# Windowed attention in front of two MLPs: key copies at the front of a step, limits loaded alone, sums five wide, splits moved

**Profiler page.** How to read it: one execution, slowest core, us unless ns; L and a number is a source line. 1 busy time by engine, 2 the same in 40 slices (tenths; PEclk the granted TensorE clock), 3 DMA queues, 4 the chain that set the end, 5 groups by cost and what they waited for, 6 DMA issues and landing times.

```text
span 517.8 us, 8513 instructions
## 1 busy us (share of the span) xinstructions
PE 489.3 (95%) x3288; PEld 415.3 (80%) x3288; DVE 260.5 (50%) x690; ACT 142.1 (27%) x362; POOL 184.4 (36%) x271
## 2 busy tenths in 40 slices
PE   5588888899999999999999999999999999999997
PEld 4367666678989898998988888888888888888885
DVE  3567777466867566666254443433433434334331
ACT  1656665434242332424111010021100102101002
POOL 4456777399999402112399900000000000000000
PEclk8578989899999999999999999999999999999999
DMA  2999951006000000036200000002000002000002
GB/s 71 243 245 231 208 177 62 1 1 244 1 2 1 0 2 1 0 91 240 78 0 0 2 0 1 0 1 81 1 0 1 1 0 82 0 1 1 1 0 81
DMA packets 17353, 27.90 MB, mean 54 GB/s; under 512 B 1632, under 2 KB 8352, under 8 KB 17312
## 3 DMA queue, kind: packets, MB, share of 16 engines
q1 hardware_dynamic: 16352, 26.95, 18.8%
q10 hardware_dynamic: 960, 0.39, 0.3%
HBM read 24.20 MB, written 3.15 MB: 53 GB/s over the span
## 4 chain that ended last, share of the span: by engine, by line
PE 82%; DVE 6%; issue 5%; ACT 5%; DMA 1%; POOL 1%; DVEq 0%; ACTq 0%
PE bank L668 25%; PE bank L650 25%; PE bank L554 12%; PE bank L581 11%; ACT pr L697 4%; PE bank L513 3%; PE bank L496 2%; PE bank L479 2%; PE bank L566 2%; DVE den L997 1%; DMA lim_i<-in_n_global 1%; POOL pr L410 1%; DVE stats L1052 1%; DVE solu L1045 1%; ACT eb L777 0%
## 5 line engine op out<-in xcount | busy, mean ns | idle before, releaser
L1132 DVE TENSOR_SCALAR gw<-bank,acol 128x512 f32<-128x512 f32 x48 | 36.0, 750 | 158.8 <-PE bank L650 158.8
L848 ACT ACTIVATE gh<-gw 128x512 fp32r<-128x512 f32 x48 | 30.4, 633 | 216.3 <-DVE gw L1134 216.3
L650 PE MATMUL bank<-xh,w1h 128*128 128x512 f32 x192 | 74.9, 390 | 0.0
L650 PE MATMUL bank<-xl,w1h 128*128 128x512 f32 x192 | 74.7, 389 | 0.0
L650 PE MATMUL bank<-xh,w1l 128*128 128x512 f32 x192 | 74.7, 389 | 0.0
L668 PE MATMUL bank<-w2h,gh 128*128 128x512 f32 x192 | 74.7, 389 | 0.0
L668 PE MATMUL bank<-w2l,gh 128*128 128x512 f32 x192 | 74.7, 389 | 0.0
L668 PE MATMUL bank<-w2h,gl 128*128 128x512 f32 x192 | 74.7, 389 | 0.0
L581 PE MATMUL bank<-lnh,woh 128*128 128x256 f32 x192 | 54.4, 283 | 0.2 <-issue 0.2
L581 PE MATMUL bank<-lnh,wol 128*128 128x256 f32 x192 | 54.3, 283 | 0.0
L581 PE MATMUL bank<-lnl,woh 128*128 128x256 f32 x192 | 54.3, 283 | 0.0
(11 more groups left out here) (101 smaller groups left out, 817.0 us busy)
## 6 DMA issues: line engine op xcount, KB each, us to landing
w_raw<-in_moe_w_in SPq DMA_DIRECT2D x4, 1024.0 KB, 6.7
w_raw<-in_moe_w_out SPq DMA_DIRECT2D x4, 1024.0 KB, 9.6
vw<-in_v SPq DMA_DIRECT2D x8, 384.0 KB
out<-ostg SPq DMA_DIRECT2D x12, 256.0 KB, 2.2
qT<-in_q SPq DMA_DIRECT2D x7, 384.0 KB, 9.4
kT<-in_k SPq DMA_DIRECT2D x7, 384.0 KB, 14.7
wi_raw<-in_moe_w_in SPq DMA_DIRECT2D x4, 512.0 KB, 14.9
wo_raw<-in_moe_w_out SPq DMA_DIRECT2D x4, 512.0 KB, 7.2
```

The lines of the kernel that those rows point to most:

```text
L650: last = nc.tensor.matmul(gps[n % 4], w[:, q, kk, P * c:P * (c + 1)], x, start=(kk == 0 and w is w1h and x is hi), stop=(kk == KD - 1 and ...
L848: nc.scalar.activation(gh[n % GRING][:, :], gw[:, n % 2, :], ACT.Copy).then_inc(gh_ready, 1)
L1132: nc.vector.tensor_scalar(dst, src, 0.0, acol[:, f:f + 1], ALU.min, ALU.mult).then_inc(gneg_done, 1)
```

**Starting point.**

- time, median of 3: 516.75 us (516.73 to 520.03)
- the profiled execution: 519.56 us, span 517.8 us
- TensorE (PE) busy: 489.3 us, 95%
- VectorE (DVE) busy: 260.5 us, 50%
- GpSimd (POOL) busy: 184.4 us, 36%
- ScalarE (ACT) busy: 142.1 us, 27%
- moved by DMA: 27.90 MB, mean 54 GB/s

**Task.**

```python
def _attn_ref(q, k, v, n_global, n_local) -> np.ndarray:
    B, H, S, D = q.shape            # 2, 8, 768, 64; n_global 8, n_local 96
    scale = 1.0 / np.sqrt(D)
    scores = scale * np.matmul(q, k.transpose(0, 1, 3, 2))
    pos = np.arange(S)
    rel = pos[:, None] - pos[None, :]
    is_global = pos[None, :] < int(n_global)
    is_local = (rel >= 0) & (rel < int(n_local))
    keep = is_global | is_local
    dist = np.where(is_global & ~is_local, float(n_local), np.abs(rel).astype(np.float32))
    slopes = 2.0 ** (-8.0 * (np.arange(H, dtype=np.float32) + 1) / H)
    bias = -slopes[:, None, None] * dist[None, :, :]
    scores = np.where(keep, scores + bias[None, :, :, :], -1000000000.0)
    scores = scores - np.max(scores, axis=-1, keepdims=True)
    a = np.exp(scores)
    a = a / (np.sum(a, axis=-1, keepdims=True) + 1e-09)
    return np.matmul(a, v).astype(np.float32)

# first MLP, 512 -> 1024 -> 512: h = x @ w_in; h * softmax(h); layer norm times g_ln; @ w_out
# second MLP, 512 -> 2048 -> 512: h = x @ w1; max(h, 0) + alpha * min(h, 0); @ w2
```

**Modification.**

- glob_keys of the next pair runs ahead of the exponentials of a pair's last step, and no longer behind them.
- The two limits are loaded alone; the queries and keys of the first pair are issued once both have landed.
- VectorE's two register loads of the route come after the first maxima; the biases of the next heads are made in steps 0 to 2 instead of 1, 4 and 7; evac_x and evac_p1 come ahead of the inverses.
- Sums, denominators and inverses are five wide, the fifth being a constant 1.
- The transposes of the first 64 queries of a tile take 84 rows instead of 116; the rest is zeroed once in pT, and the 13 memsets of pr become one.
- The weights of the first MLP are loaded and split earlier, two small vectors later.
- rel_i and far move by 4096 bytes.

```diff
--- before.py
+++ after.py
@@ -43,11 +43,14 @@
 
     LAG_T, LAG_V = 2, 4
     ROWS = (BEFORE[0] + GLOB + P) // 2
+    FIRST_ROWS = WIN // 2
     SHIFT = (BEFORE[0] - BEFORE[1]) // 2
 
     ZEROS = 2 * SHIFT
     PLACE = ZEROS + WIN
     DEEP = 4
+
+    SUMS = 5
     RING = 4
     PR = 6
 
@@ -99,9 +102,9 @@
         g_nmx = small("g_nmx", [P, 1])
         g_sum = small("g_sum", [P, 1])
         nmx = small("nmx", [P, RING, 2])
-        rsum = small("rsum", [P, 2, 4])
-        den = small("den", [P, 4])
-        inv = small("inv", [P, 2, 4])
+        rsum = small("rsum", [P, 2, SUMS])
+        den = small("den", [P, SUMS])
+        inv = small("inv", [P, 2, SUMS])
         gcol = small("gcol", [P, K1])
         acol = small("acol", [P, K2])
         b_nmx = small("b_nmx", [P, 2])
@@ -152,12 +155,12 @@
         qT = at("qT", M2 + 12288, [P, DEEP, S])
         sb = at("sb", M2 + 57344, [P, RING, 2, WIN])
         vw = at("vw", M2 + 32768, [P, DEEP, TILES, 2, P])
-        pr = at("pr", M2, [P, 2 * PR * PLACE + ZEROS])
+        pr = at("pr", M2, [P, 2 * PR * PLACE])
 
         pT = at("pT", XH + 16384, [P, 2, 2, 2, 2, P])
         TW = 2 * WIN
-        rel_i = at("rel_i", XH + 16384, [P, 2, TW], i32)
-        far = at("far", XH + 16384 + 2688, [P, TW])
+        rel_i = at("rel_i", XH + 12288, [P, 2, TW], i32)
+        far = at("far", XH + 12288 + 2688, [P, TW])
         bias = at("bias", WK, [P, H, TW])
         kT = at("kT", WK + 10752, [P, DEEP, REG * (TILES + 1)])
         tab = at("tab", M2 + 24576, [P, 3, TW])
@@ -215,7 +218,7 @@
         g_pt_done, g_pt_evac, g_pv_done, g_x_ready = (sem("g_pt_done"), sem("g_pt_evac"), sem("g_pv_done"),
                                                       sem("g_x_ready"))
         iota_done, ident_ready, zeros_ready = sem("iota_done"), sem("ident_ready"), sem("zeros_ready")
-        tab_step, bias_made = sem("tab_step"), sem("bias_made")
+        tab_step, bias_made, sums_set = sem("tab_step"), sem("bias_made"), sem("sums_set")
         glob_ready = sem("glob_ready")
         s_done, max_done, exp_done = sem("s_done"), sem("max_done"), sem("exp_done")
         den_ready, inv_ready, pn_ready = sem("den_ready"), sem("inv_ready"), sem("pn_ready")
@@ -279,6 +282,8 @@
                   .then_inc(arrived[n], 16)
 
             sp.dma_start(lim_i[:, 2:4], n_global.to_broadcast([P, 2])).then_inc(lim_in, 16)
+
+            sp.wait_ge(lim_in, 32)
             for m in range(PER_PAIR):
                 toks = slice(2 * P * m, 2 * P * (m + 1))
                 sp.dma_start(qT[:, 0, toks], q[0, :, toks]).then_inc(first_in[m], 16)
@@ -286,14 +291,15 @@
             sp.wait_ge(s_done, 1)
             load_qk(1)
             load_v(0)
-            sp.dma_start(gcol[:, :], g_ln).then_inc(vec_in, 16)
-            sp.dma_start(acol[:, :], alpha).then_inc(vec_in, 16)
+            load_weights(wi_raw, w_in, wi_in, 0)
             for u in range(1, PAIRS):
                 if u + 1 < PAIRS:
                     load_qk(u + 1)
                 load_v(u)
-                if 2 <= u < 2 + PARTS:
-                    load_weights(wi_raw, w_in, wi_in, u - 2)
+                if u < PARTS:
+                    load_weights(wi_raw, w_in, wi_in, u)
+            sp.dma_start(gcol[:, :], g_ln).then_inc(vec_in, 16)
+            sp.dma_start(acol[:, :], alpha).then_inc(vec_in, 16)
             for n in range(PARTS):
                 load_weights(wo_raw, w_out, wo_in, n)
 
@@ -354,8 +360,9 @@
             nc.gpsimd.memset(kT[:, :, 0:REG], 0.0)
             nc.gpsimd.memset(vw[0:BEFORE[0] // 2, :, 0, :, :], 0.0)
 
-            for n in range(2 * PR + 1):
-                last = nc.gpsimd.memset(pr[:, PLACE * n:PLACE * n + ZEROS], 0.0)
+            nc.gpsimd.memset(pr[:, :].rearrange("p (n c) -> p n c", c=PLACE)[:, :, 0:ZEROS], 0.0)
+
+            last = nc.gpsimd.memset(pT[:, :, :, :, :, 0:HALF], 0.0)
             last.then_inc(zeros_ready, 1)
 
             nc.gpsimd.iota(g_key_i[:, :], pattern=[[1, S]], base=0, channel_multiplier=0).then_inc(g_iota_done, 1)
@@ -412,8 +419,8 @@
                 last.then_inc(pn_ready, 1)
 
 
-            IN_AT = {7: 0, 9: 1, 10: 2, 12: 3, 13: 4, 15: 5, 16: 6, 18: 7}
-            X_AT = {19: 0, 21: 1}
+            IN_AT = {5: 0, 7: 1, 9: 2, 11: 3, 13: 4, 14: 5, 16: 6, 17: 7}
+            X_AT = {19: 0, 20: 1}
             for m in range(STEPS):
                 normalise(m)
                 if m in IN_AT:
@@ -492,9 +499,9 @@
                             for c in range(2):
 
                                 rows = slice(HALF * c, HALF * (c + 1))
-                                first = at0 + h + (ZEROS if c == 0 else 0)
-                                last = nc.tensor.transpose(ptps[c][0:ROWS, e, j, h, :],
-                                                           pr[rows, first:first + 2 * ROWS - 1:2], ident[rows, rows])
+                                first, n = ((at0 + h + ZEROS, FIRST_ROWS), (at0 + h, ROWS))[c]
+                                last = nc.tensor.transpose(ptps[c][0:n, e, j, h, :],
+                                                           pr[rows, first:first + 2 * n - 1:2], ident[rows, rows])
                 last.then_inc(t_done, 1)
 
             def values(m):
@@ -702,7 +709,8 @@
             def evac_p0(m):
                 wait(act, pv_done, m - 1)
                 act.wait_ge(t_done, m + 1)
-                nc.scalar.activation(pT[0:ROWS, m % 2, :, :, :, 0:HALF], ptps[0][0:ROWS, :, :, :, :], ACT.Copy)\
+                nc.scalar.activation(pT[0:FIRST_ROWS, m % 2, :, :, :, 0:HALF], ptps[0][0:FIRST_ROWS, :, :, :, :],
+                                     ACT.Copy)\
                     .then_inc(p0_evac, 1)
 
             def evac_x(m):
@@ -728,11 +736,6 @@
                                      ACT.Copy).then_inc(glob_ready, 1)
 
             act.dma_start(lim_i[:, 0:2], n_local.to_broadcast([P, 2])).then_inc(lim_in, 16)
-            for m in range(PER_PAIR):
-                act.dma_start(regions(0)[:, 2 * m:2 * m + 2, GLOB:REG],
-                              k[0, :, 2 * P * m:2 * P * (m + 1)].rearrange("p (t n) -> p t n", n=P))\
-                   .then_inc(first_in[m], 16)
-
             def general_pair(u):
                 act.dma_start(g_q[:, :], q[bass.ds(u, 1), :, :].rearrange("u p n -> p (u n)")).then_inc(g_in, 16)
                 act.dma_start(g_kT[:, :], k[bass.ds(u, 1), :, :].rearrange("u p n -> p (u n)")).then_inc(g_in, 16)
@@ -762,6 +765,11 @@
 
             act.wait_ge(ident_ready, 1)
             nc.scalar.activation(warm[:, :], ident[:, 0:1], ACT.Exp)
+            act.wait_ge(lim_in, 32)
+            for m in range(PER_PAIR):
+                act.dma_start(regions(0)[:, 2 * m:2 * m + 2, GLOB:REG],
+                              k[0, :, 2 * P * m:2 * P * (m + 1)].rearrange("p (t n) -> p t n", n=P))\
+                   .then_inc(first_in[m], 16)
             glob_keys(0)
             act.wait_ge(route_ready, 1)
             with act.If(act.value_load(route[0:1, 0:1], min_val=0, max_val=1) == 1):
@@ -799,10 +807,10 @@
                                          x2ps[m].rearrange("p (k n) -> p k n", k=2), ACT.Copy).then_inc(x2_evac, 1)
 
             for m in range(STEPS):
+                if m % PER_PAIR == PER_PAIR - 1 and m + 1 < STEPS:
+                    glob_keys((m + 1) // PER_PAIR)
                 exps(2 * m)
                 exps(2 * m + 1)
-                if m % PER_PAIR == PER_PAIR - 1 and m + 1 < STEPS:
-                    glob_keys((m + 1) // PER_PAIR)
                 if m >= LAG_T:
                     evac_p0(m - LAG_T)
             evac_x(STEPS - 4)
@@ -1016,16 +1024,16 @@
                 nc.vector.tensor_copy(x_or_spare[:, bass.ds(at_col, 2 * P)], banks[2][:, m % 2, 0:2 * P])\
                     .then_inc(x_ready, 1)
 
+            nc.vector.memset(rsum[:, :, SUMS - 1:SUMS], 1.0).then_inc(sums_set, 1)
             limits()
             tables()
             bias_of(0)
+            dve.wait_ge(sums_set, 1)
             dve.wait_ge(route_ready, 1)
             with dve.If(dve.value_load(route[0:1, 0:1], min_val=0, max_val=1) == 1):
                 general_keys()
                 with dve.Fori(0, B) as b:
                     general_batch(b)
-            keep_x = dve.value_load(route[0:1, 1:2], min_val=0, max_val=1)
-            spare_at = dve.value_load(route[0:1, 2:3], min_val=0, max_val=SPARE)
             dve.wait_ge(g_iota_done, 2)
 
             def b_max(g, t):
@@ -1088,13 +1096,16 @@
             for m in range(STEPS):
                 maxes(2 * m)
                 maxes(2 * m + 1)
+                if m == 0:
+                    keep_x = dve.value_load(route[0:1, 1:2], min_val=0, max_val=1)
+                    spare_at = dve.value_load(route[0:1, 2:3], min_val=0, max_val=SPARE)
+                if m + 1 < H // 2:
+                    bias_of(m + 1)
                 if m >= LAG_V:
                     evac_x(m - LAG_V)
-                inverses(m)
                 if m >= LAG_T:
                     evac_p1(m - LAG_T)
```

(3 more changed lines are left out.)

**After the run.** Change in run time: -3.0%.

| | before | after |
|---|---|---|
| time, median | 517.85 us (4 runs) | 502.22 us (500.96 to 504.02, 4 runs) |
| ratio | | 0.9696, 95% interval 0.9644 to 0.9747 |
| the profiled execution | 519.56 us, span 517.8 us | 500.96 us, span 499.2 us |
| TensorE busy | 489.3 us, 95% | 483.5 us, 97% |
| VectorE busy | 260.5 us | 261.3 us |

The account below looks back on a forecast made before the run. The prediction took a ring through VectorE and ScalarE to bound the attention loop, and TensorE what follows. Loop 9 to 10 us plus start 2 to 3 us, total 12 us, gave 504.5 us, 8 times in 10 between 500.5 and 511.

Parts of the forecast that it names:

- the start: Before the first maximum: limits loaded alone land 2 to 3 us earlier; with register loads moved, 2 to 3 us gained.
- what the loop gives up reaches the end: After the attention loop TensorE is full, so the loop's saving should reach the end if GpSimd moves up too.
- the eviction belongs in VectorE's wait, and the key copy ahead of the exponentials: Attention loop: eviction fills VectorE's 0.82 us wait for exponentials; the earlier key copy addresses 1.13 us of idle TensorE.
- a step at 3.1 to 3.2 us: Attention loop: steps run at TensorE's pace instead of some 3.55 us, 0.4 us over 23 intervals, 9 to 10 us.
- an odd width frees the denominators: Attention loop, where GpSimd splits weights: denominators an odd number wide fall from 0.83 to near 0.2 us.
- The strongest other way: 512 KB weights go ahead of keys in saturated transfers, ScalarE holds its exponentials: about 527 us; chance of slower 0.02.

**Why the prediction was right, and where it was wrong.**

The prediction was 504.5 us (500.5 to 511), and the kernel took 502.22 us. Direction and place were right. Of the sum, 9 to 10 us from the loop and 2 to 3 from the start, the first was too small, the second too large, and a term was missing. The gain was 15.6 us where 12 were forecast; the total came as near as it did because the errors partly cancel.

**The main cause: VectorE and ScalarE, each waiting for the other, no longer hold most steps of the attention loop; TensorE does.** A step ran in a ring: VectorE's maxima, ScalarE's exponentials, then VectorE's denominators, inverses and eviction of transposes, and only then the next maxima; at a pair's end ScalarE's key copy stood in it too, and GpSimd's splits (of weights and tokens into high and low parts, for the next stage) could hold the denominators up. In the profiled executions a step takes 2.96 us instead of 3.63 on average over 22 intervals, 14.8 us in all, and undisturbed steps take 2.77 us with TensorE never idle. From 60 to 80 us TensorE is busy 19.80 of 20 us instead of 16.47.

Three parts of the change carry most of it, and they depend on one another. Eviction of the transposes ahead of the inverses alone, in the kernel before, brought 2.0 us; with the key copies in front as well, 5.4 us; with weight loads and splits moved too, 14.1 of 15.7 us (by the ratios 0.9961, 0.9895, 0.9727; the whole change 0.9696). Taken out of the changed kernel one at a time, the order cost 9.3 us, the key copies 6.2 us and the splits 3.2 us by the ratios (9.1, 5.4 and 4.0 us between the medians), and left 6.5, 9.6 and 12.6 us of the gain. The loss by the splits is not clear of the noise, as its interval overlaps that of the changed kernel. The three losses sum to more than the gain, which fits several chains that close the same step, where the longest that is left sets its length. The moved splits are not the only way to the last part: with order, key copies and the rest of the change, but the splits as before, 12.6 of the 15.7 us are there. What the rest brought in that case was 7.1 us, among it an earlier start and biases that no longer stand ahead of the maxima in two steps.

**Right: what the loop gives up reaches the end.** TensorE is busy 20.00 of 20 us in the window from 80 us, where before it was first so in the window from 100 us. Start, loop and loop's end save 18.2 of the 18.6 us between the two spans.

**Right: the eviction belongs in VectorE's wait, and the key copy ahead of the exponentials.** The denominators' wait for the exponentials fell from 11.5 to 2.4 us between 16 and 80 us. With VectorE's order alone put back in the changed kernel, steps were 3.13 us again, 3.81 with a split. TensorE's six waits before the scores of a new pair, 9.5 us in all, are gone; with the key copies alone put back they were seven, 7.7 us in all.

**Wrong in size: a step at 3.1 to 3.2 us.** The loop was to give 9 to 10 us and gave 14.8. TensorE's pace was read as busy time per step (2.95 and 3.09 us), from windows in which the granted clock was 0.91. That is no floor: part of that busy time was matmuls at 1.2 GHz, in stretches that followed TensorE's idle times and went with them. The scores took 1.40 us at the lower clock and 0.80 us at the higher, the values 1.97 and 1.09 us. Between 27 and 40 us the granted clock averaged 0.74 before, with TensorE busy 10.6 of 13 us, and 1.00 after, with 12.6 of 13 us. Over the kernel TensorE's busy time fell by 5.8 us. In the trace of before, scores at 88.03 and at 90.79 us already showed a step of 2.76 us at full clock. Of that trace:

```profile
66.33 1.40 PE L479 MATMUL bank<-kT,qT 64*64 64x168 f32 x16 [1.13 <-issue]
...
90.79 0.80 PE L479 MATMUL bank<-kT,qT 64*64 64x168 f32 x16
```

**Wrong in mechanism: an odd width frees the denominators.** With sums of four columns in the changed kernel the time was 502.64 us, the same. Five columns that started 0.11 us into GpSimd's subtraction took 1.20 us, until its end, and a conversion of three columns took 0.75 us beside a memset and 0.17 us otherwise. What decides is timing: the denominators often start just ahead of the subtraction (0.17 us at 44.13 us, the subtraction starting at 44.20), or meet a shorter instruction of GpSimd. The trace of before had it already. The denominators of 0.83 us, from 87.83 to 88.66 us, ended 0.03 us behind this subtraction, which is of a split of tokens and not, as the prediction read it, of weights:

```profile
87.36 1.27 POOL L371 TENSOR_TENSOR xl<-x_or_spare,xh 128x512 fp32r<-128x512 f32 x1
```

The Trainium skill ("Advanced Engine Details and Errata", Mode Summary) has the two-port mode of VectorE for sources and destinations in SBUF whose major dimensions are both even, or both odd, above one and equal, and says that it and GpSimd block each other. By that rule widths of 3, 4 and 5 wait and single columns do not, and the traces agree: 0.75, 2.40 and 1.20 us against four single columns in 0.34 us.

**Wrong in size: the start.** Of 2 to 3 us, 1.0 us came (first reciprocal at 15.77 and 14.74 us). The limits landed 1.33 us earlier and not 2 to 3, and their conversion of four columns then stood until GpSimd was through with its memsets, or before with a memset and an iota: 7.30 us before, 7.02 after. Converted column by column it was through in 0.34 us, and the first maximum came at 10.32 instead of 11.92 us. So the conversion passed on 0.28 us, and VectorE's wait before the first maximum fell by 1.2 us with the register loads behind it: the first maximum came 1.46 us earlier (13.38 and 11.92 us), of which 1.0 us was left at the first reciprocal.

**Missing: the loop's end.** Before, TensorE waited 1.87 us for the last split of tokens and then ran at 1.2 GHz for a while; after, neither is there, and the last interval between reciprocals falls from 7.9 to 5.5 us. With the old schedule of loads and splits put back in the changed kernel, a wait of 2.07 us was there again and the interval took 6.8 us, but the clock stayed full. So the wait goes with the moved splits; what keeps the clock up at this place was not tried.

**The strongest other way did not come.** Weights ahead of keys were to hold up ScalarE, for about 527 us. ScalarE did wait for keys, but for 2.9 us in three waits between 16 and 80 us; the other keys had landed ahead of their copy.

Open: executions of one kernel spread by several us in most of these kernels (3.1 us for the changed one, 6.7 us for order and key copies alone, 507.6 to 514.3 us), and only one execution of each has a trace. With the three parts together that trace has TensorE stop for 2.81 us in the middle of a group of transposes, with no releaser shown, with a granted clock of 0.50 from 54 to 56 us behind it, so its time holds some 3 us that may have nothing to do with the three parts. What causes the stop was not tried.

**What to carry to other kernels.**

Where several engines close one ring, moving a single link may bring little (2 us here) although the whole is worth 15: list every chain that closes a step, and what its length becomes when the others are gone. For the same reason what a part is worth depends on which others are in: the moved splits brought 8.7 us on top of two parts and 3.2 us as the last of all. Take the floor of a stage from back-to-back starts of the bounding engine at full granted clock, not from its busy time per step, which can hold slow clock from around the waits. And before counting on an earlier arrival, look at what else runs on the engines that take it up: the first small conversion here waited for a memset and gave back 1 us of the 1.3 us gained.

**What was not expected of the hardware.**

- A small TENSOR_SCALAR or conversion of VectorE on three to five columns that starts during a longer instruction of GpSimd ends with it, whatever its own length: 1.20 us (1.28 us subtraction), 2.40 us (three memsets in a row), 0.75 us (0.94 us memset), against 0.17 us alone. Single columns and copies from PSUM (0.69 us beside GpSimd's splits) went on undisturbed.
- 0.1 us decides: denominators of four columns at 38.38 us with a subtraction from 38.44 us took 0.17 us, as did five columns at 44.13 us with one from 44.20 us; five columns at 32.57 us with one from 32.46 us took 1.20 us.
